# Local v loads moved in the first and the last batch, and half of the strided k copies put on VectorE, in a fused attention and two-MLP kernel

## What was changed

Before, POOL issued all six local v loads of the first batch ahead of its first subtraction. After, it issues tiles 0 and 1 there, 2 and 3 behind the subtraction of group 0, 4 behind that of group 1, and 5 behind that of group 2. In the first batch the strided k fills with odd numbers (f = 5, 7) are copied by VectorE instead of ScalarE, and the counting of copies is adapted. The last batch's six local v loads are issued by the sync engine, behind the strided v loads of the batch before, and have semaphores of their own; POOL issues those of batches 0 to 2.

```diff
+        v_last = [sem(f"v_last_{g}") for g in range(L_TILES)]
...
+        def load_v_local(eng, b, t):
+            view = v.rearrange("b h s d -> s b h d")
+            wait(eng, ctxed, (b - 1) * GROUPS + t + 1 if b else 0)
+            s0 = max(0, t * L_ROWS - STRIDE)
+            eng.dma_start(v_l[:, t, :, 0:D], view[s0:s0 + P, b, 0:NH, :]).then_inc((v_in if b + 1 < B else v_last)[t], 16)
...
+        V0_AT = {None: (0, 1), 0: (2, 3), 1: (4,), 2: (5,)}
+
         def by_vector(b, kind, f):
-            return b == 0 and kind == 0 and f % 2 == 1
+            return b == 0 and f % 2 == 1 and (kind == 0 or f >= FILLS // 2)
+
+        V_FILLS = [FILLS * kind + f for kind in range(2) for f in range(FILLS) if by_vector(0, kind, f)]
...
                 load_v_strided(b, 4)
+                if b + 1 == B - 1:
+                    for t in range(L_TILES):
+                        load_v_local(sp, b + 1, t)
...
-            for t in range(L_TILES):
-                load_v_local(0, t)
+            for t in V0_AT[None]:
+                load_v_local(pool, 0, t)
             for b, g in attention_steps():
                 if g < GROUPS:
                     shift(b, g)
-
-                if 4 <= g < 4 + L_TILES and b + 1 < B:
-                    load_v_local(b + 1, g - 4)
+                if b == 0:
+                    for t in V0_AT.get(g, ()):
+                        load_v_local(pool, 0, t)
+
+                if 4 <= g < 4 + L_TILES and b + 2 < B:
+                    load_v_local(pool, b + 1, g - 4)
...
-            if 0 <= i < FILLS and i % 2:
-                eng.wait_ge(fill_dve, i // 2 + 1)
+            by_v = sum(f <= i for f in V_FILLS)
+            if i in V_FILLS:
+                eng.wait_ge(fill_dve, by_v)
             elif i >= 0:
-                eng.wait_ge(fill_out, i // 2 + 1 if i < FILLS else i + 1 - FILLS // 2)
+                eng.wait_ge(fill_out, i + 1 - by_v)
...
-                pe.wait_ge(v_in[g], 16 * (1, NH)[kind] * (b + 1))
+                if kind == 0 and b == B - 1:
+                    pe.wait_ge(v_last[g], 16)
+                else:
+                    pe.wait_ge(v_in[g], 16 * (1, NH)[kind] * (b + 1))
...
-            def fill_copy_v(f):
-                dve.wait_ge(filled, f + 1)
-                for dst, src in fill_copies(0, f):
+            def fill_copy_v(b, kind, f):
+                dve.wait_ge(filled, b * (2 * FILLS) + FILLS * kind + f + 1)
+                for dst, src in fill_copies(kind, f):
                     c = dve.tensor_copy(dst, src)
                 c.then_inc(fill_dve, 1)
```

More of the change, by code:

```diff
@@ L481, in _ @@
         def _(pool):
[L482 to L486, removed]
             pool.memset(ones[:, :], 1.0).then_inc(ones_made, 1)
@@ L1274, in _ @@
             for f in range(1, FILLS_0, 2):
-                fill_copy_v(f)
+                fill_copy_v(0, 0, f)
             dve.wait_ge(masks_in, 16)
@@ L1282, in _ @@
                     if by_vector(*f):
-                        fill_copy_v(f[2])
+                        fill_copy_v(*f)
                 if (e := behind(b, g, LAG_CX)) and e[1] < GROUPS:
```

## The computation

```python
# attention: B, H, S, D = 4, 8, 576, 64; stride 32
scores = scale * q @ k^T
mask_local   = (rel >= 0) & (rel < 32)                 # heads 0..3
mask_strided = (rel >= 0) & (k_pos % 32 == q_pos % 32) # heads 4..7
attn = softmax(where(mask, scores, -1e9)); out = attn @ v
x = out.transpose(0, 2, 1, 3).reshape(2304, 512)
# mixture: 8 experts, F = 1024, Sinkhorn gates P
out = sum_e P[:, e] * (relu(x @ w1[e]) @ w2[e])
# second net: elu(out @ w_in) @ w_out, F2 = 2048
```

## The kernel as it stood

| | before |
|---|---|
| median of 3 runs | 2024.55 us (2022.31 to 2024.57) |
| the profiled execution's own time | 2024.88 us |
| its span in the profile | 2023.1 us |
| mean granted clock of TensorE | 0.998 |
| PE busy | 1999.9 us (99%) |
| VectorE (DVE) busy | 1419.8 us (70%) |
| ScalarE (ACT) busy | 897.4 us (44%) |
| POOL busy | 1180.3 us (58%) |

### Its profile

The page is one execution under the profiler, slowest core; times in us unless marked ns, Lnnn a source line. Parts: engine busy times, 40 slices in busy tenths (PEclk is TensorE's granted clock), DMA queues, the critical chain, the costliest instruction groups (busy, mean ns, idle before and its releaser), DMA issues. The chain is left out here.

```text
span 2023.1 us, 29911 instructions
## 1 busy us (share of the span) xinstructions
PE 1999.9 (99%) x10655; PEld 1810.5 (89%) x10655; DVE 1419.8 (70%) x2462; ACT 897.4 (44%) x1664; POOL 1180.3 (58%) x1544
## 2 busy tenths in 40 slices
PE   8989999999999999999999999999999999999999
PEld 7878999999999999999999998999999999998998
DVE  5777866666667676666666778776666666778876
ACT  5763433333334333333333577433333333477775
POOL 5566655555556575555555567675555555657663
PEclk9999999999999999999999999999999999999999
DMA  8722222222212221222222212322222222212221
GB/s 144 148 44 84 63 75 72 63 66 80 64 63 74 64 72 63 64 81 65 63 72 74 63 63 63 105 73 63 63 75 73 63 64 81 65 63 63 95 73 53
DMA packets 147780, 147.71 MB, mean 73 GB/s; under 512 B 52144, under 2 KB 113840, under 8 KB 147632
## 3 DMA queue, kind: packets, MB, share of 16 engines
q1 hardware_dynamic: 145168, 142.15, 24.3%
q0 software_dynamic: 1152, 3.15, 0.7%
q10 hardware_dynamic: 1312, 0.49, 0.1%
HBM read 141.05 MB, written 4.72 MB: 72 GB/s over the span
## 5 line engine op out<-in xcount | busy, mean ns | idle before, releaser
L561 POOL TENSOR_TENSOR w_lo<-w_raw,w_hi 128x256 fp32r<-128x256 f32 x480 | 353.0, 766 | 718.8 <-ACT w_hi L954 718.8
L803 PE MATMUL psum<-w_hi,h_hi 128*128 128x512 f32 x1440 | 562.1, 390 | 0.6 <-issue 0.6
L805 PE MATMUL psum<-w_hi,h_lo 128*128 128x512 f32 x1440 | 561.9, 390 | 0.0
L804 PE MATMUL psum<-w_lo,h_hi 128*128 128x512 f32 x1440 | 560.4, 389 | 0.0
L1239 DVE SCALAR_TENSOR_TENSOR acc<-psum,prob_eps,acc 128x512 f32<-128x512 f32 x516 | 386.3, 750 | 228.6 <-PE psum L805 218.3
L744 PE MATMUL psum<-x_hi_a,w_hi 128*128 128x384 f32 x1296 | 434.7, 335 | 3.6 <-DVE c L1206 3.6
L747 PE MATMUL psum<-x_hi_a,w_lo 128*128 128x384 f32 x1296 | 434.5, 335 | 0.0
L746 PE MATMUL psum<-x_lo_a,w_hi 128*128 128x384 f32 x1296 | 433.6, 335 | 0.0
L554 POOL TENSOR_TENSOR w_lo<-s_tmp,w_hi 128x256 fp32r<-128x256 f32 x480 | 348.1, 755 | 7.2 <-ACT w_hi L949 7.2
L805 PEld LDWEIGHTS psum<-w_hi,h_lo 128*128 128x128 f32 x1440 | 270.3, 188 | 56.5
L803 PEld LDWEIGHTS psum<-w_hi,h_hi 128*128 128x128 f32 x1440 | 270.2, 188 | 49.8 <-issue 0.9
(11 more groups left out here) (125 smaller groups left out, 2811.8 us busy)
## 6 DMA issues: line engine op xcount, KB each, us to landing
w_raw<-in_moe_w_dram SPq DMA_DIRECT2D x192, 512.0 KB, 3.7
w_raw<-in_moe_w_in_dram SPq DMA_DIRECT2D x24, 512.0 KB, 3.5
w_raw<-in_moe_w_out_dram SPq DMA_DIRECT2D x24, 512.0 KB, 3.7
v_l<-in_v_dram POOLq DMA_DIRECT2D x24, 128.0 KB, 3.9
out_dram<-acc SPq DMA_DIRECT2D x2, 1536.0 KB, 6.2
raw_l_q<-in_q_dram SPq DMA_DIRECT2D x8, 288.0 KB, 7.0
raw_s_q<-in_q_dram SPq DMA_DIRECT2D x16, 144.0 KB
raw_s_k<-in_k_dram SPq DMA_DIRECT2D x16, 144.0 KB
```

Source lines behind the costliest of these rows:

```text
L561: pool.tensor_tensor(w2_lo[n % 2][piece], w2_raw[piece], w2_hi[n % 2][piece].bitcast(f32), ALU.subtract).then_inc(w2_lo_s, 1)
L803: pe.matmul(dst, h_hi[:, i, kk, js], w2_hi[s][:, i, :], start=(i == 0), stop=False)
L804: pe.matmul(dst, h_hi[:, i, kk, js], w2_lo[s][:, i, :], start=False, stop=False)
L805: mm = pe.matmul(dst, h_lo[:, i, kk, js], w2_hi[s][:, i, :], start=False, stop=(i == 1))
```

## On the chip

The edit hardly moved the run time (-0.15%).

The changed kernel takes 2021.58 us in the median of 17 runs (2019.23 to 2024.71), the kernel before 2024.55 us in 17 runs (2022.01 to 2029.12). The ratio is 0.9985, 95% interval [0.9979, 0.9992]: 3.0 us faster, between 1.6 and 4.3 us.

A forecast was written before the change was run, and what follows sets the result against it. TensorE was taken to set the pace where the change acts, with short stalls. Terms 2.7 + 1.5 + 0.7 + 1.2 = 6.1 us took 2024.55 to 2018.4 us, range 2014.5 to 2022.0.

The forecast's parts named there:

- three first-batch terms: First batch: strided q wait gone (2.7 us), half-speed time back (1.5 us), strided k copies split (0.7 us).
- TensorE's wait for strided q would go: First batch at 15.9 us: with four v tiles issued later, q lands as TensorE reaches it; about 2.7 us off.
- Half a clock would come back: First batch, about 17.5 to 23.5 us: without idle time the clock mostly stays up; some 2 us back, 1.5 counted.
- Sharing the strided k copies: First batch: ScalarE's second pair no longer waits behind the first; about 0.9 of the 1.6 us wait remains, 0.7 off.
- Later stages are TensorE-bound and keep it: After the places changed: TensorE sets the pace in later stages, so the whole 6.1 us sum is kept.
- Batch 2, forecast at 1.2 us: Batch 2: without v issues between POOL's additions, TensorE's 1.1 us wait behind its late subtraction shrinks; 1.2 us off.
- the way to slower that I named: Last batch: local v lands 2 us late tile after tile, VectorE's copies delay masks; 2029 us; chance of slower 0.04.

The follow-up runs named there:

- first-batch parts alone: Changed kernel with the last batch's local v loads given back to POOL: 2024.29 us against 2023.62 for before, ratio 0.9996 [0.9987, 1.0005].

## Review

### Why the prediction was right in direction and twice too large

Four terms were to take off 6.1 us, to 2018.4 us; measured were 3.0 us (2024.55 to 2021.58, ratio 0.9985 [0.9979, 0.9992]). The main cause of what was measured is that POOL no longer issues the last batch's v loads. Below, the lead is how far a trace is ahead of the one trace of the kernel before at the same instruction. In batch 2 the lead grows by 2.13 us, to 0.01 us the same, in the four traces that have this part, and by 0.05 us or less in the five that do not. In time, the full change and the same kernel with these loads back on POOL differ by 2.2 us (ratios to before 0.9985 and 0.9996), and this part alone took 2022.23 us against 2024.16 (ratio 0.9993 [0.9984, 1.0002], so that time by itself does not shut out zero; the traces carry this). The three first-batch terms, forecast at 4.9 us, together measured a ratio of 0.9996 [0.9987, 1.0005], about 0.8 us with an interval from 2.6 faster to 1.0 slower. The two parts, each alone, add up to 2.2 us; with these intervals that agrees with 3.0 but doesn't prove the split to the last tenth.

**TensorE's wait for strided q would go, worth 2.7 us: right.** The wait was 2.88 us before and 0.25 us after. With the order of v alone it was 0.32 us, in three more kernels with the new order 0.40, 0.71 and 0.86. It was long again, 2.45 us, in one of the two kernels in which ScalarE issued four more loads at the start.

**Half a clock would come back, worth 1.5 us: right in size, but not kept.** Before, the granted clock of TensorE was 0.50 (1.2 of 2.4 GHz) for 6.8 us from 17.1 us on, from within the 2.88 us wait. After, it was full there, and the lead grew by 1.53 us from the strided q fill to the sixth group (3.30 to 4.83). But a stretch of 3.4 us at 0.50 came at 26.9 us, behind waits of only 0.74 and 1.06 us, and took 1.6 us. Nor is the length of the stretch tied to the change: with the last batch's v alone and the first batch untouched it was 3.4 us instead of 6.8.

**Sharing the strided k copies would give 0.7 us: wrong.** Alone it measured 1.0001 [0.9993, 1.001]; the trace shows that nothing is won. TensorE's wait for ScalarE's copies of strided k is 0.49 us shorter (1.55 to 1.06), as VectorE's copy of 0.92 us runs beside them. But VectorE works in program order, and its copy stands ahead of the division of the same step: TensorE stood still for 0.74 us in front of a context that waits for that division. With the copies behind the division this wait was gone and the one for strided k was 1.52 us. I had priced the copy on the engine that it left, and not on the work behind it on the engine that it went to.

**"Later stages are TensorE-bound and keep it": the step that failed.** The lead of the full change at the seventh group was 4.63 us, which looks like the 4.9 forecast, but partly by luck: 0.67 us of it is that TensorE came to the wait for strided q at 15.22 instead of 15.89 us, and a trace with the first batch untouched came there at 15.19. The three terms themselves gave 2.63, 1.53 and about -0.25 us. Of the 4.63 us, the half-clock stretch at 27 us took 1.64, and 0.16 more went at the last strided v tile of batch 0; 2.83 were left. In the three other kernels of the table below that tile took 1.9 to 2.6 us. The sync engine issues one strided load after another, without a pause, until that tile; TensorE reads it 1.5 to 1.6 us behind the end of its issue at the earliest:

| kernel | end of the issue, us | TensorE starts on it | it waited | lead kept |
|---|---|---|---|---|
| before | 48.52 | 51.13 | no | |
| full change | 46.75 | 48.24 | 0.16 | 2.83 |
| order of v alone | 46.96 | 48.59 | 1.74 | 2.48 |
| full, copies behind the division | 48.52 | 50.10 | 1.92 | 0.97 |
| first-batch parts alone | 48.56 | 50.16 | 2.44 | -0.18, then -1.7 |

(The 0.16 us is the fall of the lead there, 2.99 to 2.83 us. The first-batch parts alone started on the tile 0.97 us ahead of before, and lost that and more in 6.8 us at half clock that began at 49.6 us.) Before, TensorE came 51.13 - 48.52 = 2.61 us behind the end of the issue, so it had 1.0 us of room. What is kept of a lead at that tile is that room and what the row of issues itself is earlier: 1.0 + 1.77 = 2.8 for the full change, 1.0 + 1.56 = 2.6 for the order alone, 1.0 + 0 = 1.0 with the copies behind the division. When the row ended, the order in which v is loaded did not decide: it was between 46.75 and 48.56 us in four executions with the new order, and at 48.52, 48.24 and 47.28 us in three with the old one. By this sum, an estimate, the half-clock stretch at 27 us cost the full change next to nothing: of 4.6 us all but 2.8 would have been lost 20 us later, as the order of v alone, without that stretch, went from 4.44 to 2.48 us. That in these waits the row of issues and not the bandwidth was the limit is seen in the DMA engines, busy 17% in a microsecond of the 2.44 us wait. With the tile's load exchanged with that of strided k, the wait moved to strided k (4.40 us), with the DMA engines busy 60 to 73%, so there both may have had a part. A lead carried over the end of batch 0 with the row made shorter was not shown: the two kernels that tried it, by 72 KB issued early from ScalarE, had no lead left by then. The Trainium skill, "DMA: Bandwidth & Descriptors", section "Rules for kernel authors", says that spreading transfers over the issuing engines doesn't help bandwidth, as all use the same 16 DMA engines, and only saves sequencer time. The traces agree as far as they go: with those transfers on ScalarE's queue strided q was there at 18.06 and 17.21 us, and without them at 15.4 to 16.4 us in four traces.

**Batch 2, forecast at 1.2 us: mechanism right, size too small.** POOL's additions of 1.83 us and issues of 0.77 us were one chain there, and I counted the one wait of TensorE, 1.09 us, that stood last. There were four between 97 and 107 us, 2.99 us together before, and they were 1.05 after; the lead grew by 2.13 us. The forecast had the sync engine free for the last batch's v at about 112 us and the first tile there near 116. It began on them at 104.3 us, took 0.54 us each, and the first tile was read at 113.6 us without a wait, so the way to slower that I named (v late in the last batch) did not come about and was not as near as I had it. In the full change's trace a half-clock stretch at 112 us took 0.6 us back; with the last batch's v alone there was none and 4.20 us were kept to the end of attention.

### What to carry to other kernels

Before you add up the waits that a change removes early on, find the next load whose issue stands in an unbroken row, and take the distance from the end of its issue to its first use in the trace before: of a lead larger than that distance (less the landing) the excess is lost there, unless the row itself ends earlier, and however busy the engine is in between. Here 4.44 us became 2.48. When you move issues off an engine whose chain others wait for, add up all the waits behind that chain (2.99 us here became 1.05) and not only the last; when you move a copy onto an engine, look at what stands behind it in that engine's program order. A single pair of traces can differ by 2 us in a start in which the DMA engines are full, with the same program there; look for gains that are the same in every pair.

### What the runs showed of the hardware

- The granted clock fell to 0.50 behind short waits, and not by their length alone: behind 0.74 and 1.06 us it fell in the full change (for 3.4 us) and again with one tile moved to ScalarE (for 6.8 us), and didn't with the same two waits in the first-batch parts alone and in the k copies alone; single waits of 1.55 and 1.74 us with the order of v alone brought no fall. A wait of 1.46 us at the last context of batch 2 stands in all ten traces: behind it the clock fell for 3.4 us in two of them and stayed up in eight. At 10.9 us it fell for 3.4 us in two traces (the order of v alone, and the full change with one tile moved to ScalarE), behind waits of 1.42 us or less, and not in the full change with the copies behind the division, whose waits there were 1.00, 0.34 and 1.11 us.
- Kernels that are the same up to there gave different first batches: with the old order of v and the same loads the wait for strided q was 2.88, 2.29 and 3.27 us in three executions.
- Issuing a 128 KB tile of local v took POOL 0.77 us and the sync engine 0.54 us. Four strided transfers took the sync engine 7.4 us while the DMA engines were full and 3.4 us later on.
